# Scan stage of a gated scan plus two expert layers: half of one batch's gate columns moved behind a slot sum on TensorE

### What is the reference?

```python
mag = np.sqrt(a_re * a_re + a_im * a_im)
scale = np.minimum(mag, 0.999) / (mag + 1e-06)
a_re_n, a_im_n = (a_re * scale, a_im * scale)
for t in range(S):
    new_re = ar * S_re - ai * S_im
    new_im = ar * S_im + ai * S_re
    S_re, S_im = (new_re + kv, new_im)        # kv = outer(k[t], v[t])
    y[:, :, t] = np.einsum('bhd,bhde->bhe', q[:, :, t], S_re)
...
logits = x @ w_gate                           # x: y, heads side by side
h = np.maximum(np.einsum('ecd,edf->ecf', disp, w1), 0.0)
y = np.einsum('ecf,efd->ecd', h, w2)
...
return (x @ w_a * (x @ w_b)) @ w_out
```

### Which lines change?

Batch 1's 32 gate columns are issued in two halves: columns 0 to 15 where all 32 stood, columns 16 to 31 behind `slot_sum(1)`. The mark that `gate_columns_out(1)` waits for is now that of the second half.

```diff
-            def gate_columns(b):
+            def gate_columns(b, lo=0, hi=H // 2 * NC):
...
-                for r in range(H // 2 * NC):
+                for r in range(lo, hi):
                     g_, j = divmod(r, NC)
                     m = nc.tensor.matmul(x[:, 2 * g_:2 * g_ + 2, j, :], VT[b][:, r, :], wg2[:, g_], start=True, stop=True)
                 return pe.done(m)
...
             gate_columns_out(0, m_gc)
-            m_gc = gate_columns(1)
+            gate_columns(1, 0, H // 4 * NC)
             scan(TI + 6, 2 * TI)
             scaled(3)
             negated(3)
...
             slot_inverse(0)
             slot_squares(1)
             slot_sum(1)
+            m_gc = gate_columns(1, H // 4 * NC)
             gate_columns_out(1, m_gc)
             scan(2 * TI, 2 * TI + 2)
             scaled(4)
             negated(4)
```

### What did one profiled run look like?

One profiled execution on the slowest core, in us unless ns is written; L12 is line 12 of the kernel. 1 busy time (PEld: TensorE's weight loads), 2 busy tenths in 40 slices (PEclk: granted clock), 3 DMA queues, 4 the chain that ended last, 5 costly groups with the idle time before them and its releaser, 6 DMA issues.

```text
span 568.3 us, 11362 instructions
## 1 busy us (share of the span) xinstructions
PE 526.7 (93%) x4223; PEld 494.3 (87%) x4224; DVE 471.5 (83%) x1104; ACT 311.8 (55%) x725; POOL 49.4 (9%) x62
## 2 busy tenths in 40 slices
PE   1559997799999989999999999999999999999996
PEld 0327765589999979999999998899999999999995
DVE  5999999979889898877777877997897868987574
ACT  5656557756546577877777786644453415322120
POOL 1000000001121230000000000640000000002022
PEclk9877898999999999999999999999999999999999
DMA  8999021599323137657765646220022000001011
GB/s 319 282 388 348 28 119 62 157 252 325 84 66 91 33 111 232 231 193 254 263 213 186 238 145 28 85 85 1 0 85 85 1 1 2 0 1 57 1 57 55
DMA packets 46327, 73.36 MB, mean 129 GB/s; under 512 B 16520, under 2 KB 38792, under 8 KB 45384
## 3 DMA queue, kind: packets, MB, share of 16 engines
q1 hardware_dynamic: 44360, 67.97, 38.1%
q0 software_dynamic: 1920, 4.75, 2.6%
HBM read 55.76 MB, written 16.97 MB: 128 GB/s over the span
## 4 chain that ended last, share of the span: by engine, by line
PE 73%; DVE 21%; ACT 2%; issue 2%; DMA 1%; POOL 1%; SPq 0%; DVEq 0%; POOLq 0%
PE psum L1493 20%; PE psum L1612 12%; PE psum L1138 11%; PE psum L1194 11%; PE psum L912 4%; DVE region L376 4%; PE psum L713 4%; PE psum L863 3%; PE psum L1534 3%; PE psum L914 3%; DVE region L381 3%; DVE region L429 2%; DVE queries L429 1%; DVE region L340 1%; DVE region L442 1%
## 5 line engine op out<-in xcount | busy, mean ns | idle before, releaser
L1493 PE MATMUL psum<-xch,wch 128*128 128x256 f32 x352 | 97.7, 282 | 0.3 <-ACT cross L1519 0.2
L1493 PE MATMUL psum<-xch,wcl 128*128 128x256 f32 x352 | 97.6, 281 | 0.0
L1493 PE MATMUL psum<-xcl,wch 128*128 128x256 f32 x352 | 93.5, 280 | 0.0
L1596 ACT ACTIVATE gh<-left 128x512 fp32r<-128x512 f32 x36 | 22.7, 631 | 109.5 <-DVE left L1589 101.8
L1493 PEld LDWEIGHTS psum<-xch,wch 128*128 128x128 f32 x352 | 66.3, 188 | 1.1 <-ACT cross L1519 0.9
L1493 PEld LDWEIGHTS psum<-xch,wcl 128*128 128x128 f32 x352 | 66.0, 188 | 0.0
L1493 PEld LDWEIGHTS psum<-xcl,wch 128*128 128x128 f32 x352 | 64.2, 189 | 0.0
L1138 PE MATMUL psum<-xh,w1h 128*128 128x224 f32 x192 | 52.7, 275 | 1.6 <-DVE xl L1017 1.6
L1194 PE MATMUL psum<-hh,w2h 128*128 128x224 f32 x192 | 53.7, 280 | 0.0
L1194 PE MATMUL psum<-hh,w2l 128*128 128x224 f32 x192 | 52.7, 275 | 0.0
L1138 PE MATMUL psum<-xl,w1h 128*128 128x224 f32 x192 | 52.7, 274 | 0.0
(11 more groups left out here) (220 smaller groups left out, 1458.1 us busy)
## 6 DMA issues: line engine op xcount, KB each, us to landing
raw<-w SPq DMA_DIRECT2D x14, 1536.0 KB, 6.5
sorted_x<-region SPq DMA_DIRECT2D x8, 579.0 KB, 14.6
queries<-qk SPq DMA_DIRECT2D x4, 1152.0 KB, 24.9
xrow<-sorted_x SPq DMA_DIRECT2D x7, 579.0 KB, 6.9
region<-x_rows SPq DMA_DIRECT2D x14, 288.0 KB, 3.7
queries<-w SPq DMA_DIRECT2D x2, 1536.0 KB, 14.7
x_rows<-region SPq DMA_DIRECT2D x5, 576.0 KB, 3.4
region<-a SPq DMA_DIRECT2D x2, 1152.0 KB, 8.9
```

What stands on the lines that cost most here:

```text
L1493: m = nc.tensor.matmul(o, (wch, wcl)[i][:, f % NWS, w_, :], (xch, xcl)[j][t][:, x, :], start=start and n_ == 0, stop=stop and n_ == len(pa ...
L1596: m_g[k] = act.done(ss.activation(gh[k % GB3][:], left[:].rearrange("p i c -> p (i c)"), ACT.Copy))
```

### How fast was the old version?

| what | value |
|---|---|
| time, median of 3 runs | 571.12 us (570.65 to 571.37) |
| the profiled execution | 569.52 us, span 568.3 us |
| TensorE (matmul) busy | 526.7 us, 93% |
| VectorE busy | 471.5 us, 83% |
| ScalarE busy | 311.8 us, 55% |
| chain that ended last, by engine | PE 73%, DVE 21%, ACT 2%, issue 2% |
| chain, the scan's two lines | L376 4%, L381 3% |

### Did it help?

The edit cost 0.64% of the run time.

The changed kernel takes 575.36 us (573.44 to 576.47, six runs) where the kernel before takes 571.25 us, a ratio of 1.0064 with a 95% interval of 1.0043 to 1.0085. Twelve further runs gave 575.5 us and a ratio of 1.0073 (1.0042 to 1.0104). The change costs about 4 us. Of the kernel before, 51 of the 58 executions timed beside the kernels of the experiments are used; the other seven, at 580.73 us and above, were in a slow state and are left out.

A forecast was written before the change was run, and what follows sets the result against it. The prediction took VectorE to set the pace from 70 to 76 us, fed just in time by ScalarE. Slot 1's operand, 3.8 us late, gave 571.1 + 3.8 = 574.9 us, range 574.0 to 576.6 us.

The forecast's parts named there:

- The mechanism it named: Scan stage: copy and negations precede slot 1's logarithm on ScalarE, so VectorE gets its operand at 76.4 us, not before 72.63.
- A second path: TensorE's warming matmuls also wait for ScalarE's copy of the gate columns, about 3.4 us, which stays under 3.8 us.
- the 3.8 us of the logarithm's delay: Slot 1's logarithm begins at 74.1 us; with the exponential, 2.33 us, VectorE's operand comes at 76.4 us, 3.8 us later.
- The slot sum: Slot sum 1 on TensorE starts at 63.44 us, not 64.34, and ends at 69.4 us in place of 70.0, gaining about 0.6.
- The columns: The moved half batch of gate columns, 32 records, takes about 2.9 us behind the slot sum, ending at 72.3 us.
- the copy with the negations: ScalarE's copy of the gate columns and negations, 1.73 us, can only begin at 72.3 us, ahead of slot 1's logarithm.
- half a microsecond off: A faster slot sum takes off half a microsecond.
- a lower clock in the warming matmuls and the next slot sum: A lower TensorE clock for the warming matmuls and the next slot sum could add 1 to 2 us.
- The rival that did not come: A later transfer wait, not set by this stage, already covers the whole delay; time stays 571.1 us; chance of same 0.04.

### Why the prediction came true, and where its sum was off

**The outcome and its main cause.** The prediction was slower, 574.9 us, and 575.36 us was measured. The mechanism it named holds and is the main cause of the loss: VectorE waits for slot 1's inverse, which ScalarE's order now holds back. In the changed kernel ScalarE's copy of the gate columns and two negations stand between slot sum 1 and slot 1's logarithm, and the copy has to wait for the moved columns. In the trace the columns took 2.82 us behind the sum, the copy and the negations 1.64 us until the logarithm started (70.99 to 72.63 us), the logarithm and the exponential another 2.30 us, and VectorE, which had been busy for 5.93 of the 6 us from 70 to 76 us, waited 2.11 us. Its product started at 74.97 us in one trace and 75.57 us in another, where it had started at 72.63 us: 2.3 and 2.9 us later, carried to the end of the stage. With the logarithm put ahead of the copy, the product was back at 72.85 us. The Trainium skill, in "TensorE: Matmul & The Clock Gate", section "Architectural detail", states that ScalarE and VectorE keep strictly to the order of their queues; the trace agrees, with 8.38 us in which ScalarE stood idle in front of the copy while the sum that the logarithm needed had been done since 68.30 us.

**A second path, rightly put under the first, but sized by its wait alone.** The prediction said that the warming matmuls also wait for the copy, about 3.4 us, and that this stays under the 3.8 us of the logarithm's delay. It did stay under in both traces. The warming started 1.89 and 2.49 us later than before, and slot 2's logarithm 3.66 us (84.01 against 80.35 us) and 2.57 us later, the first because the warming ran at the lower clock. On this path slot 3's last exponential ended 0.52 us and 2.30 us before slot 3's product started, so it set nothing, but once by little. It does count when the first path is repaired: with the logarithm put ahead of the copy, which pushes the copy and the warming back further, slot 3's product waited for this path, started at 109.50 us in place of 107.48 us, and the kernel took 572.97 us. Only with half of the warming matmuls dropped as well, and the rest in another bank, did it come back, to 571.3 us; that shorter warming in the kernel before gave 571.71 us, no gain.

**Terms that were mis-sized.** The slot sum was to be done at 69.4 us; it was done near 68.3 us in one trace and 68.9 us in the other. Most of this is that ScalarE's squares began at 60.41 and 60.81 us in place of 61.24 us, as the sum ahead of them had ended earlier at its clock. So the product's delay was 2.3 and 2.9 us, not 3.8 us. The columns (2.82 us for 2.9 us) and the copy with the negations (1.64 us for 1.73 us) were nearly right. The range, 574.0 to 576.6 us, is not quite what its own terms give: half a microsecond off and up to 2 us on 574.9 us make 574.4 to 576.9 us.

**What the prediction had not got.** It looked for a lower clock in the warming matmuls and the next slot sum. In one trace the warming did run at a granted clock of 0.51 (73 to 76 us) and took 8.38 us in place of 6.61 us, off the path that set the end. The clock that counted was elsewhere: the first 72 matmuls of the expert stage took 9.90 us in both traces of the changed kernel and 8.27 us in the one trace of the kernel before. With the 2.36 us of the scan stage these 1.63 us make the 3.9 us between the two traces. The kernel before with only its warming shortened, no column moved, had the 9.90 us too, so they come about without the change. The prediction's 3.8 us thus came out near the measured 4.1 us partly by luck: the delay in the stage was smaller than it had reckoned, and the clock of a later stage made up the rest.

**The rival that did not come.** A later wait that covers the delay was not found: slot 3's product (2.33 us later) and the start of the expert stage (2.36 us later) carry the whole of it.

**How the 4.1 us divide, and what stays open.** The traces put 2.4 to 3.1 us into the stage that was changed. The times at equal mean granted clock give an estimate of 3.2 us, from 51 runs of the kernel before and 18 of the changed one, and leave about 0.7 us to a lower clock, which the changed kernel met more often: 8 of its 18 runs at 0.967 or below, against 3 of the 51. Whether that is the change's doing, and by what way, no run settles. Only one execution of the kernel before was traced.

ScalarE's order by itself costs less than the change where the clock is the same and high. With the copy alone put behind the slot sum and no column moved, the median was 575.32 us, as much as with the change, but it is made of two groups. Five runs at mean clocks of 0.972 to 0.975 took 570.8 to 572.9 us, with a median of 571.49 us, about 0.8 us over the 570.7 us of the kernel before at these clocks. Seven at 0.959 to 0.966 took 574.4 to 578.6 us, and the kernel before has one run in 51 at such clocks. Three traced executions, at 571.87, 573.87 and 576.05 us, had the product at 73.53, 75.52 and 74.76 us and the 72 matmuls at 8.27, 9.90 and 11.21 us. Why this kernel met the lower clock so often stays open.

### What carries over to other kernels?

Before an instruction is moved on one engine, list what waits for its result on the other engines and what stands behind that waiter in its queue: here 2.8 us of matmuls drew a copy, two negations and a logarithm behind them. In the kernel before, that copy and those negations ran in time in which ScalarE was idle anyway; behind the moved matmuls they stood in front of work that VectorE was waiting for. With nothing left waiting behind the moved matmuls the kernel took 571.3 us, as before, so the early start of the sum was not shown to be a gain even then. When one path is repaired, look for a second one of nearly the same length before the repair is counted, and see whether the repair lengthens it. And where one program's times differ by several microseconds, compare runs of the same mean clock before the medians.

### What did the runs show of the hardware that had not been expected?

The same kernel's executions differ by several microseconds through TensorE's granted clock: 571.87 and 576.05 us in two traced executions of the kernel with only the copy put behind the sum, where two stretches at a lower clock make up the difference. The first 72 expert matmuls took 8.27 us in two of ten traces, 9.90 us in six, and 11.21 and 11.35 us in two, in kernels with and without the change. In slot sum 1, with the copy behind it, the pairs of records became short at 67.42 us in one execution and at 69.29 us in another. The Trainium skill, in "TensorE: Matmul & The Clock Gate", section "What's actually happening", states that the point at which the clock rises is a matter of a phase that runs on regardless of the kernel's start; these traces agree, with 67.42 and 69.29 us for the same instructions, which had begun only 0.54 us apart (63.71 and 64.25 us). The 1.87 us between the two are more than the 500 ns either way that the section gives.

What TensorE did just before does not tell which clock the expert stage gets. In one execution it was busy for 0.44 of the 2 us from 210 to 212 us and the 72 matmuls, from 211.74 us on, ran at 1.00 and took 8.27 us; in one of another kernel, with 0.43 of those 2 us and a start at 211.68 us, the granted clock was 0.71 and 0.50 in the next two stretches of 2 us, and they took 9.90 us. The clock also fell while TensorE had work: in the kernel before, TensorE was busy without a gap from 62 to 68 us, and the granted clock was 1.00 from 62 to 64 us, in the gate columns, and 0.51 from 66 to 68 us, in the slot sum right behind them.
